# Reordering the loads of the second layer's weight pieces on the sync queue

## What was changed

The sync engine's program for the second layer issues the up pieces of step n+1 ahead of the down pieces of step n. The first two steps' up pieces are issued at the start. The store of a finished pair of token blocks moves too: it stood behind the loads of the next pair's first two steps, and now stands behind the up load of the next pair's fourth step (part 3) and the down load of its third (part 2). The loop is written out; no compute engine's program changes.

```diff
-            def load_part2(n, part):
-
-                for i in range(PIECES2):
-                    if i < PIECES1 or not isinstance(n, int) or n:
+            def load_part2(n, pieces):
+
+                for i in pieces:
+                    if i < PIECES1 or n:
                         sp.wait_ge(w_split[i], sent2(i, n))
-                    sp.dma_start(raw_w[:, i, :], weights2[part, i]).then_inc(w_in[i], 16)
+                    sp.dma_start(raw_w[:, i, :], weights2[n % PARTS2, i]).then_inc(w_in[i], 16)
...
-            load_part2(0, 0)
-            load_part2(1, 1)
-            for pair in range(PAIRS):
-                with sp.Fori(2, PARTS2) as part:
-                    load_part2(PARTS2 * pair + part, part)
-                if pair < PAIRS - 1:
-                    for part in range(2):
-                        load_part2(PARTS2 * (pair + 1) + part, part)
-                    store(slice(PAIR * pair, PAIR * (pair + 1)), slice(0, KC), TILES2 * PARTS2 * (pair + 1))
+            load_part2(0, range(PIECES2))
+            load_part2(1, (0, 1))
+            for n in range(1, STEPS2):
+                if n + 1 < STEPS2:
+                    load_part2(n + 1, (0, 1))
+                load_part2(n, (2, 3))
+                pair, part = divmod(n - 1, PARTS2)
+                if pair and part == 1:
+                    store(slice(PAIR * (pair - 1), PAIR * pair), slice(0, KC), TILES2 * PARTS2 * pair)
```

## The computation

```python
def _moe2_ref(x, w_in, w_out) -> np.ndarray:
    h = x @ w_in
    r = np.maximum(h, 0.0)
    g = r * r
    return (g @ w_out).astype(np.float32)

def reference(**kwargs):
    ...
    attn_out = _attn_ref(**attn_kwargs)
    B, H, S, D = attn_out.shape
    x = np.ascontiguousarray(attn_out.transpose(0, 2, 1, 3)).reshape(B * S, H * D)
    x = _moe_ref(x=x, **moe_kwargs)
    return _moe2_ref(x=x, **moe2_kwargs)
```

## Where the time went without the edit

| what | value |
|---|---|
| median of 3 executions | 1006.69 us |
| the profiled execution, its time | 1006.14 us |
| its span | 1004.3 us |
| mean granted TensorE clock | 0.993 |
| TensorE busy with matmuls | 951.4 us (95%) |
| POOL busy | 531.6 us (53%) |
| granted clock, 800 to 850 us | 1.00 |
| granted clock, 850 to 900 us | 0.93 |

### Its profile

How to read it: one execution, slowest core, us unless ns; L and a number is a source line. 1 busy time by engine, 2 the same in 40 slices (tenths; PEclk the granted TensorE clock), 3 DMA queues, 4 the chain that set the end, 5 groups by cost and what they waited for, 6 DMA issues and landing times. The chain is left out here.

```text
span 1004.3 us, 15484 instructions
## 1 busy us (share of the span) xinstructions
PE 951.4 (95%) x5224; PEld 851.7 (85%) x5224; DVE 670.2 (67%) x1132; ACT 375.2 (37%) x658; POOL 531.6 (53%) x401
## 2 busy tenths in 40 slices
PE   7989999999999999999999999999989998989998
PEld 5868878878888887788888889989889898989988
DVE  6866567656577556757755587757778666656666
ACT  4743435433444334333322234233423324223231
POOL 2444355534545554433333467575866758667671
PEclk9999999999999999999999999999999999989999
DMA  6613323233233222132222211212132121221212
GB/s 214 190 57 105 103 80 106 86 126 109 87 99 108 86 76 91 63 95 63 63 63 63 74 43 43 84 42 85 42 108 81 42 84 43 97 93 42 84 42 84
DMA packets 44354, 83.98 MB, mean 84 GB/s; under 512 B 5008, under 2 KB 6416, under 8 KB 44304
## 3 DMA queue, kind: packets, MB, share of 16 engines
q1 hardware_dynamic: 43872, 82.95, 26.1%
q10 hardware_dynamic: 432, 0.43, 0.2%
HBM read 78.64 MB, written 4.72 MB: 83 GB/s over the span
## 5 line engine op out<-in xcount | busy, mean ns | idle before, releaser
L400 POOL TENSOR_TENSOR w_lo<-raw_w,w_hi 128x512 fp32r<-128x512 f32 x168 | 222.2, 1343 | 300.8 <-ACT w_hi L849 300.8
L614 PE MATMUL bank<-x_hi,w_hi 128*128 128x384 f32 (+3 forms) x816 | 297.2, 364 | 24.6 <-POOL w_lo L426 19.2
L614 PE MATMUL bank<-x_hi,w_lo 128*128 128x384 f32 (+3 forms) x816 | 290.0, 355 | 0.0
L614 PE MATMUL bank<-x_lo,w_hi 128*128 128x384 f32 (+3 forms) x816 | 289.8, 355 | 0.0
L614 PEld LDWEIGHTS bank<-x_hi,w_hi 128*128 128x128 f32 x816 | 154.0, 189 | 48.5 <-issue 20.1
L614 PEld LDWEIGHTS bank<-x_hi,w_lo 128*128 128x128 f32 x816 | 154.0, 189 | 15.8
L614 PEld LDWEIGHTS bank<-x_lo,w_hi 128*128 128x128 f32 x816 | 154.3, 189 | 14.0
L614 PE MATMUL bank<-w_hi,w2o_hi 128*128 128x384 f32 x384 | 131.1, 341 | 7.4 <-DVE acc L1204 5.9
L614 PE MATMUL bank<-w_hi,w2o_lo 128*128 128x384 f32 x384 | 130.1, 339 | 0.0
L614 PE MATMUL bank<-w_lo,w2o_hi 128*128 128x384 f32 x384 | 130.1, 339 | 0.0
L1107 DVE TENSOR_TENSOR acc<-bank,acc 128x512 f32 (+2 forms) x220 | 128.2, 628 | 0.0
(11 more groups left out here) (78 smaller groups left out, 1396.6 us busy)
## 6 DMA issues: line engine op xcount, KB each, us to landing
raw_w<-weights SPq DMA_DIRECT2D x240, 256.0 KB, 2.9
q_sb<-qT SPq DMA_DIRECT2D x16, 288.0 KB, 3.2
k_sb<-kT SPq DMA_DIRECT2D x32, 144.0 KB, 3.7
v_sb<-v_local SPq DMA_DIRECT2D x8, 390.0 KB, 4.6
out<-acc SPq DMA_DIRECT2D x2, 1536.0 KB, 6.7
v_sb<-v_strided SPq DMA_DIRECT2D x8, 325.0 KB, 4.1
out<-acc SPq DMA_DIRECT2D x4, 384.0 KB, 2.5
mask_sb<-consts_bf ACTq DMA_DIRECT2D x1, 224.0 KB, 4.4
```

Of the source, the lines that this page charges most:

```text
L400: nc.gpsimd.tensor_tensor(lo, raw_w[:, i, :], hi.bitcast(F32), ALU.subtract).then_inc(w_split[i], 1)
L614: mm = nc.tensor.matmul(ps[:, 0:width], w[:, col:col + P], x, start=(first and p == 0), stop=(last and p == 2), skip_group_check=True)
```

## Measured

New time over old: 0.9966, so close to no change.

The change made the kernel 0.34% faster: 1003.32 us median of 20 executions (999.54 to 1007.51) against 1007.08 us (1004.23 to 1011.27) of the kernel before, a ratio of 0.9966 with a 95% interval of 0.9954 to 0.9978. The forecast had been 35 us; the measured gain is under 4.

What follows compares the result with a forecast made beforehand. It took a loop of POOL and the sync queue to set the second layer's pace: 38 us over 21 steps plus about 2 made 40, less about 5 for new waits left 35, so 972 us, between 964 and 985 us.

Steps and rivals of the forecast that it cites:

- the loop of POOL and the load queue: Second layer: POOL idles 4.91 us for an up load queued behind the down load that waited for POOL.
- the 12.3 us forecast: POOL's own work per step, 17.2 less 4.9 us, claimed to fall below TensorE's so both waits go.
- TensorE's own work is 15.77 us a step: Time for 90 matmuls at the pace of the undisturbed end, which runs 138 in 24.18 us.
- the calculation from periods: Second layer: 17.60 less 15.77 us gives 1.83 us a step, 38 us over 21 steps, from 604.52 to 974.08 us.
- the recorded waits of 18.6 us: TensorE's 16 recorded waits for POOL's L426, said to understate the gain as a matmul's modelled end reaches into the gap.
- the step ahead of the 21: The step before the 21 counted ones, claimed to give about 2 us more, making 40 us.
- new waits on VectorE and the operand work at the pair borders: Loss of about 5 us taken off the 40 us gain, leaving 35 us.
- the two 3 us waits at the pair borders: TensorE's two waits for L1204, put down to ScalarE being held by the late up load behind the store.
- the clock was the strongest way to lose: Gapless stage granted only 0.89: kernel would end near 1014 us; given little weight.
- The 417 us: Time forecast for the stage's 24 steps of 15.77 us, against 425 us were the granted clock only 0.89.

## Review

### Why the prediction was right or wrong

**The measured outcome, first.** Loading the up pieces early took away the wait of TensorE for POOL, and almost all of the gain went into a new wait for VectorE. POOL now makes the wide low part of the sums (2.41 us) and the down low parts (3.99 us) just when VectorE squares the hidden values. Both engines' operations then slow down or wait for each other: the long square takes 2.46 us instead of 1.36, the short one 1.64 instead of 0.92. The squares stand ahead of the additions that free TensorE's output banks, so the banks come late, and TensorE waited 23.3 us for them (19 recorded waits) where it had waited 19.2 us for POOL. An ordinary step went from 17.21 us (mean of 19) only to 16.92 us, and the two long ones at the pair borders from 20.71 and 21.58 to 20.34 and 20.43 us; there two more low parts stand ahead of the squares. The number that shows the cause: in the changed kernel with POOL held until the squares are done, nothing else altered, the squares took 1.36 and 0.55 us, a step came down to 15.60 us and the kernel from 1003.3 to 966.5 us.

**That the old pace was set by the loop of POOL and the load queue: right.** The 4.91 us that POOL idled in each step for the up load are gone, and TensorE's waits for POOL fell from 19.2 to 0.6 us. POOL's own work stayed below TensorE's, as forecast: 16.92 us less its two idle times of 2.81 and 1.29 us leaves 12.8 us a step, against the 12.3 us forecast.

**That TensorE's own work is 15.77 us a step and the stage would give up to 40 us: right in size, but only with one more change.** The kernel with POOL held gained 40 us, at 15.60 us a step. So the calculation from periods (17.60 against 15.77 us, from the 138 matmuls in 24.18 us at the end of the chain) was sound, and better than the recorded waits of 18.6 us, about half of it. The 2 us that it added for the step ahead of the 21 are not seen as such: counted from L977 to L977, that step took 14.76 us before and 17.17 us with POOL held, at a granted clock of 1.00 and 0.90.

**That new waits on VectorE and the operand work at the pair borders would cost about 5 us: this is the step that failed. They cost 35 us.** The prediction saw that the additions free the banks with half a microsecond to spare (before, the first addition ended at 812.72 us and TensorE wrote that bank at 813.24), and then took VectorE's durations from the trace of before as if they were fixed. They had been measured while POOL idled. The change moved the wide low part (L426) from 13.2 us behind the start of L977 to 5.7 us behind it (816.27 less 803.04, 812.41 less 806.73; the rows stand below), and so put it and the down low parts on top of the squares, which grew by 1.10 and 0.72 us (medians); the half microsecond was gone and 1.3 us a step were lost (16.92 against 15.60). Over the 19 steps of 16.92 us that is 25 us; the two border steps cost another 9.6 us (20.34 and 20.43 against 15.60). These 35 us are nearly all of the 37 us that lie between the changed kernel and the one with POOL held. With the short square put behind the additions, which gives the banks back 1.6 us sooner and leaves the long square slow, the kernel took 979.3 us: the lateness of the banks is what costs. The first and second of these rows are of the kernel before, the third and fourth of the changed one:

```profile
803.04 0.49 ACT L977 ACTIVATE p_sb<-bank 128x384 f32<-128x384 f32 x1 [2.26 <-PE bank L614]
816.27 2.38 POOL L426 TENSOR_TENSOR w_lo<-s_raw,w_hi 128x1024 fp32r<-128x1024 f32 x1
```

```profile
806.73 0.49 ACT L977 ACTIVATE p_sb<-bank 128x384 f32<-128x384 f32 x1 [4.53 <-PE bank L614]
812.41 2.41 POOL L426 TENSOR_TENSOR w_lo<-s_raw,w_hi 128x1024 fp32r<-128x1024 f32 x1 [2.81 <-ACT w_hi L867]
```

**Why the overlap doesn't go away by itself.** POOL waits for ScalarE's high part of the sums (L867), which follows a product of TensorE's step, and the long square follows the last product of the same step, about 1 us after. Both hang on TensorE, so they meet in every step: the period is 16.91 to 16.93 us in 18 of the 19 ordinary steps, and POOL's idle time ahead of L426 is 2.81 us at 795, 812, 829 and 968 us alike. Before, POOL hung on its own loop instead, and its idle time for the DMA lay over the squares.

**That the two 3 us waits at the pair borders came from the store: borne out by the two traces, not isolated by a run.** The queue of the sync engine, ScalarE and VectorE before, at the first border (start us, us):

```profile
733.27 0.68 SPq L377 DMA_DIRECT2D out<-acc  x1
734.28 20.73 SPq L373 DMA_DIRECT2D raw_w<-weights  x6
```

```profile
740.94 0.42 ACT L861 ACTIVATE w_hi<-raw_w 128x256 fp32r<-128x256 f32 x1 [10.13 <-DMA raw_w<-weights]
741.51 0.63 ACT L849 ACTIVATE w_hi<-raw_w 128x512 fp32r<-128x512 f32 x1 [0.16 <-DMA raw_w<-weights]
742.05 0.47 ACT L986 ACTIVATE hid<-bank 128x384 f32<-128x384 f32 x1
```

```profile
742.56 0.88 DVE L1237 TENSOR_TENSOR hid<-hid 128x384 f32<-128x384 f32 x1 [3.66 <-ACT hid L986]
743.36 1.94 DVE L1204 COPY acc<-bank 128x384 f32<-128x384 f32 x4
```

The weight loads start behind the store, ScalarE waits 10.13 us for one, and the relu that VectorE needs (L986) stands behind that wait in ScalarE's program; TensorE then waited 2.9 us for the banks of L1204, the copies that stand for the additions in a pair's first part. After, the up load no longer stands behind the store and the second step behind the border takes 16.91 us instead of 20.71; TensorE's waits for L1204 fell from 5.9 us in two waits to 3.2 us in three. But the changed kernel has a long step of 20.34 us two steps sooner, from the two operand low parts ahead of the slowed squares (the second took 2.22 us against 0.95 for the first), so this gain too was given back.

**That the clock was the strongest way to lose: not borne out.** The granted clock from 600 to 950 us is 0.99 both before and after, and 1.00 in the kernel with POOL held, with TensorE busy through all of those 350 us. In one short stretch it did fall: in the second step of the changed kernel it was 0.91 (1.00 before), and that step was 3.2 us longer. The 417 us that the prediction set beside the clock's 425 do not fit the trace of before: its 23 steps from the first L977 to the last take 396.3 us, and with one more of 17.2 us they come to 413. What took the gain was an engine that both traces show well under full use (VectorE busy 69% of the time from 600 to 950 us before, and 77% after).

### What to carry to other kernels

Before work of POOL is moved, look at which VectorE operations with two SBUF inputs it will run beside in its new place, and reckon that they take longer there (here 1.8 to 3 times as long, 1.36 to 2.46 us and 0.55 to 1.64 us); a duration read from a trace holds only beside the neighbours it had. Where an operation frees a PSUM bank for TensorE, look at its slack and at what stands ahead of it in its engine's order. A wait that keeps two engines apart can be worth more than what it delays: with POOL held it idled 84.0 us in all for the squares, where it had idled 60.6 us for ScalarE, and the kernel became 37 us faster.

### What the runs showed of the hardware

POOL's operations, and those of VectorE that read both inputs from SBUF, delay one another by a large part of an instruction. In the changed kernel the long square (L1234) starts at 813.56 us while POOL's L426 runs from 812.41 to 814.82; it ends at 816.03, which is 1.2 us after L426's end, about its own 1.36 us. The short square took 1.64 us beside POOL and 0.55 alone, three times as long. POOL pays as well: its L415, one of the sums of the up pieces, took 2.32 us beside VectorE's L1243 (median of the changed kernel) and 0.74 with POOL held until the squares are done. Operations of VectorE with one input from PSUM (L1206, 0.54 us, and L1195, 0.56 us) were the same in all five kernels.

The Trainium skill, in "SBUF — State Buffer", section "SBUF: two separate sides", says that a GpSimd instruction that reads SBUF and a VectorE instruction with two SBUF inputs take one shared pair of ports as an exclusive lock, and that the one that comes second is blocked until the first has ended. The trace agrees: the long square, both of whose inputs lie in SBUF, ends about as if it had started at the end of POOL's L426 (1.2 us behind it), and the additions that read PSUM don't change.

The granted clock was 1.00 through 350 us in which TensorE had no recorded gap, in the kernel with POOL held until the squares are done.
